# A fused attention and two MLPs in Strassen form: second softmax moved within a round, w_out pieces refilled after three cuts, two token sums on GpSimd

## What was changed

The order of the attention's steps within a round is new: the first softmax comes at slot 1 and not 3, and the second one (back to norm2) at slots 9 to 14 and not 14 to 18. The preparation of w_in (prep) goes to slots 17 to 22 in all rounds. The blocks of w_out are cut in the order 0, 1, 6, 2, 3, 4, 5; the first three are raw blocks, and the buffer is refilled as soon as those three are cut and the four sums are made. Three of the cuts move to the head. Two of the four token sums, mix_y 0 and 3, move from VectorE to GpSimd, with a semaphore for each engine; mix_y 3 moves from a chunk's last slot to the next chunk's first. The wait of the first fold of a chunk is for six sums and not eight. The core of the diff (left out are the names of the semaphores and the final waits):

```diff
@@ -41,6 +41,7 @@
 AT_Y = {"P1": 7, "P2": 10, "P5": 11, "P6": 12, "P3": 13, "P7": 14, "P4": 15}
 NY_W = 7 * CHUNKS
 RING_Y = 8
+MADE_Y = (0, 1, 6, 2, 3, 4, 5)
 
 NF = DF2 // P
 NPAIR = NF // 2
@@ -124,6 +125,8 @@
         put("load_v", 1)
         stage("pack_T", 0)
         stage("scores2", 0, 0), stage("scores2", 0, 1)
+        for n in range(3):
+            put("cut_wy", MADE_Y[n])
         put("mix_wy", 0)
         put("load_q", 1)
         stage("back", 0, 0)
@@ -140,19 +143,19 @@
         for c in range(NB):
             at[PERCHUNK * c + 1].append(("build",))
         if x < B:
-            for slot, name, g in ((0, "scores1", 0), (2, "scores1", 1), (3, "soft1", 0), (3, "soft1", 1),
-                                  (6, "turn1", 0), (6, "recip1", 0), (7, "turn1", 1), (7, "recip1", 1), (8, "pack", 0),
-                                  (10, "pack_T", 0), (11, "scores2", 0), (12, "scores2", 1), (14, "back", 0),
-                                  (15, "exp2", 0), (15, "back", 1), (16, "norm2", 0), (16, "exp2", 1), (16, "back", 2),
-                                  (17, "norm2", 1), (17, "exp2", 2), (18, "norm2", 2), (18, "turn2", 0),
-                                  (19, "turn2", 1), (20, "turn2", 2)):
+            for slot, name, g in ((0, "scores1", 0), (1, "scores1", 1), (1, "soft1", 0), (1, "soft1", 1),
+                                  (3, "turn1", 0), (3, "recip1", 0), (4, "turn1", 1), (4, "recip1", 1), (5, "pack", 0),
+                                  (6, "pack_T", 0), (7, "scores2", 0), (8, "scores2", 1), (9, "back", 0),
+                                  (10, "exp2", 0), (11, "norm2", 0), (11, "back", 1), (12, "exp2", 1),
+                                  (13, "norm2", 1), (13, "back", 2), (13, "turn2", 0), (14, "exp2", 2), (14, "norm2", 2),
+                                  (15, "turn2", 1), (16, "turn2", 2)):
                 at[slot].append((name, x, g))
             if x + 1 < B:
-                at[3].append(("load_pk", x + 1))
-                at[9].append(("load_v", x + 1))
-                at[13].append(("load_q", x + 1))
-            at[20].append(("cut_a", x, 0))
-            at[22].append(("cut_a", x, 1))
+                at[2].append(("load_pk", x + 1))
+                at[6].append(("load_v", x + 1))
+                at[9].append(("load_q", x + 1))
+            at[16].append(("cut_a", x, 0))
+            at[18].append(("cut_a", x, 1))
         else:
             at[6].append(("load_x", 0))
             for k in range(4):
@@ -163,24 +166,21 @@
             at[4].append(("load_wo3", 0))
             for c in range(2):
                 at[8 + 2 * c].append(("cut_wo3", 0, c))
-        if r == 0:
-            at[1].append(("load_w2", 0))
-        if r < B - 1:
-            at[17].append(("load_w2", r + 1))
-        for k, slot in enumerate((5, 6, 7, 9, 11, 13, 15) if r else (10, 11, 12, 13, 15, 19, 20)):
+        at[3].append(("load_w2", r))
+        for k, slot in enumerate((17, 18, 18, 19, 20, 21, 22)):
             at[slot].append(("prep", r, k))
-        at[17 if r else 21].append(("store_w2", r))
+        at[23].append(("store_w2", r))
         if r == 0:
             at[0][:0] = ("turn2", 0, 2), ("cut_a", 0, 1)
-            for n, slot in enumerate((1, 2, 3, 4, 5, 6, 7, 10, 11, 15, 16, 17, 18, 19, 20, 21, 23)):
-                at[slot].append(("cut_wy", n))
-            at[9].append(("load_wy_raw", 1))
-            at[14].insert(0, ("mix_wy", 1))
-            at[19].append(("load_wy_raw", 2))
+            at[2].append(("load_wy_raw", 1))
+            at[16].append(("load_wy_raw", 2))
+            at[14].append(("mix_wy", 1))
             at[22].append(("mix_wy", 2))
+            for n, slot in enumerate((2, 3, 4, 5, 7, 9, 15, 16, 17, 18, 19, 20, 21, 23)):
+                at[slot].append(("cut_wy", 7 * ((n + 3) // 7) + MADE_Y[(n + 3) % 7]))
         if r == 1:
-            for n, slot in enumerate((0, 1, 2, 3)):
-                at[slot].insert(0, ("cut_wy", 17 + n))
+            for n in range(4):
+                at[n].insert(0, ("cut_wy", 14 + MADE_Y[3 + n]))
         return at
 
     def multiply_y(self, g, c):
@@ -203,8 +203,10 @@
         if e == 4:
             self.put("cut_y", g, 0)
         if e == 7:
-            for k in (1, 2, 3):
-                self.put("mix_y", g, k)
+            self.put("mix_y", g, 1)
+            self.put("mix_y", g, 2)
+        if g and e == 0:
+            self.put("mix_y", g - 1, 3)
         if g and e < 3:
             for c in range(2 * e + 1, 2 * e + 3):
                 self.put("cut_y", g - 1, c)
@@ -502,6 +505,10 @@
         def loads_of(i):
 
             return len(range(NY_W + (i - NY_W) % RING_Y, i + 1, RING_Y))
+
+        def made_wy(i):
+
+            return 7 * (i // 7) + MADE_Y.index(i % 7) + 1
 
         def stored_wy(q, i):
 
@@ -643,7 +650,7 @@
                     g, c = args
                     i, product = 7 * g + c, PRODUCTS_Y[c]
                     if i < NY_W:
-                        q.wait_ge("wy_lo", i + 1)
+                        q.wait_ge("wy_lo", made_wy(i))
                     else:
                         q.wait_ge(f"wy_in{i % RING_Y}", 16 * loads_of(i))
                     q.wait_ge("yl", i + 1)
@@ -792,7 +799,7 @@
                     s, = args
                     g, part = s // CHUNK, s % CHUNK // NJ
                     if g and part == 1:
-                        q.wait_ge("mixed_y", 4 * g)
+                        q.wait_ge("mixed_p", 2 * g)
                     elif g:
                         q.wait_ge("product_y", multiplied(g - 1, (0, None, 1, 4)[part]))
                     q.wait_ge("gate_val", 2 * s + 1)
@@ -800,7 +807,8 @@
                                  ).then_inc(sems["tanh"], 1)
                 elif name == "cut_y":
                     g, c = args
-                    q.wait_ge("mixed_y", 4 * g + (1, 3, 2, 3, 4, 4, 3)[c])
+                    q.wait_ge("mixed_d", 2 * g + (0, 2, 1, 2, 1, 0, 2)[c])
+                    q.wait_ge("mixed_p", 2 * g + (1, 0, 1, 0, 2, 2, 0)[c])
                     e.activation(yh[c][:, :, :], y[c][:, :, :], ACT.Copy).then_inc(sems["yh"], 1)
                 elif name == "fold" and args[0] % CHUNKS == 0:
                     g, c = args
@@ -951,16 +959,18 @@
                     q.wait_ge("silu", s + 1)
                     e.scalar_tensor_tensor(yy, yy, 0.5, bank[(j + 1) % NBANK][:, 0:HALF], ALU.mult,
                                            ALU.mult).then_inc(sems["y_ready"], 1)
-                elif name == "mix_y":
+                elif name == "mix_y" and args[1] in (1, 2):
                     g, k = args
                     if g:
-                        q.wait_ge("product_y", multiplied(g - 1, (2, 3, 6, 5)[k]))
-                    q.wait_ge("y_ready", CHUNK * g + (8 if k else 4))
-                    if k in (1, 2):
-                        q.wait_ge("mixed_y", 4 * g + k)
-                    to, of, less = ((2, y12, y[0]), (3, y[4], y[2]), (6, y[1], y[3]), (5, y[4], y12))[k]
+                        q.wait_ge("product_y", multiplied(g - 1, 3 * k))
+                    q.wait_ge("y_ready", CHUNK * g + 8)
+                    if k == 1:
+                        q.wait_ge("mixed_p", 2 * g + 1)
+                    else:
+                        q.wait_ge("mixed_d", 2 * g + 1)
+                    to, of, less = ((3, y[4], y[2]), (6, y[1], y[3]))[k - 1]
                     e.tensor_tensor(y[to][:, :, :], of[:, :, :], less[:, :, :], ALU.subtract
-                                    ).then_inc(sems["mixed_y"], 1)
+                                    ).then_inc(sems["mixed_d"], 1)
                 elif name == "fold":
                     g, c = args
                     first, product = g % CHUNKS == 0, PRODUCTS_Y[c]
@@ -969,7 +979,7 @@
                             m, h = {"P1": (0, 0), "P5": (2, 1), "P6": (0, 1), "P7": (2, 0)}[product]
                             part = x3[place_x3(g // CHUNKS, h)[0]][:, m + d, :]
                             q.wait_ge("product_y", multiplied(g, c, d))
-                            q.wait_ge("sum_y", 8 * g)
+                            q.wait_ge("sum_y", 8 * (g - 1) + (6 if product == "P1" else 8))
                             e.tensor_tensor(part, acc[d if product != "P5" else 2 + d][:, 0:HALF], part, ALU.add
                                             ).then_inc(sems["kept_y"], 1)
                     for d in range(2):
@@ -1082,13 +1092,21 @@
                                     ALU.mult).then_inc(sems["a_ready"], 1)
                 elif name == "cut_wy":
                     i, = args
-                    q.wait_ge("wy_hi", i + 1)
+                    q.wait_ge("wy_hi", made_wy(i))
                     w = wy[i % RING_Y]
                     of = wy_mix[i % RING_Y][:, 1] if 1 < i % 7 < 6 else wy_block(i)
                     if i >= RING_Y:
                         q.wait_ge("product_y", multiplied((i - RING_Y) // 7, (i - RING_Y) % 7))
                         stored_wy(q, i - RING_Y)
```

(17 more changed lines are left out.)

## The computation

```python
def attention(q, k, v, p):                       # 8 batches, 8 heads, 576 tokens, head 64, 32 packing rows
    p_packed = sm_attn(p, k, v)                  # softmax(p k^T / 8) v
    return sm_attn(q, p_packed, p_packed)        # softmax(q pp^T / 8) pp

x = attention(...).reshape(4608, 512)
g = x @ w_gate;  val = x @ w_val                 # 512 -> 1536
x = (g * sigmoid(g) * val) @ w_out               # 1536 -> 512, w_out is what the change fetches and cuts
h = x @ w_in                                     # 512 -> 2048
g = where(h >= 1, h, where(h <= -1, 0, (h + 1)**2 / 4))
out = g @ w_out2                                 # 2048 -> 512
```

## Baseline

| | before |
|---|---|
| measured time, median of 3 (range) | 1555.12 us (1554.88 to 1556.19) |
| the profiled execution's own time | 1555.48 us |
| its span in the trace | 1553.6 us |
| TensorE busy | 1485.1 us (96%) |
| VectorE busy | 812.2 us (52%) |
| ScalarE busy | 783.7 us (50%) |
| GpSimd busy | 734.9 us (47%) |
| TensorE in the chain that ended last | 88% of the span |
| one subtraction of 128x576 on GpSimd (line 1110) | 1446 ns |

### One profiled run, no edit

One profiled execution on the slowest core, in us unless ns is written; L12 is line 12 of the kernel. 1 busy time (PEld: TensorE's weight loads), 2 busy tenths in 40 slices (PEclk: granted clock), 3 DMA queues, 4 the chain that ended last, 5 costly groups with the idle time before them and its releaser, 6 DMA issues.

```text
span 1553.6 us, 26503 instructions
## 1 busy us (share of the span) xinstructions
PE 1485.1 (96%) x10232; PEld 1324.1 (85%) x10232; DVE 812.2 (52%) x1627; ACT 783.7 (50%) x1610; POOL 734.9 (47%) x801
## 2 busy tenths in 40 slices
PE   5786999999999999999999999999999999999999
PEld 3675889798888888889899898888989888889887
DVE  4564667676776766677853352343243334234222
ACT  3452544445354454544445574465465556456444
POOL 1554654655555456555754443434344343434342
PEclk9887999999999999999999999999999999999999
DMA  8836978888888897678665344335426345424331
GB/s 294 279 139 224 328 265 262 255 283 262 274 257 271 260 291 238 213 253 288 204 221 191 115 151 168 114 124 184 134 96 223 96 142 176 141 97 162 117 118 66
DMA packets 162765, 309.76 MB, mean 199 GB/s; under 512 B 14160, under 2 KB 102224, under 8 KB 162640
## 3 DMA queue, kind: packets, MB, share of 16 engines
q0 software_dynamic: 48240, 163.34, 33.1%
q1 hardware_dynamic: 114400, 144.72, 27.4%
HBM read 263.45 MB, written 44.56 MB: 198 GB/s over the span
## 4 chain that ended last, share of the span: by engine, by line
PE 88%; DVE 4%; DMA 2%; issue 2%; ACT 2%; POOL 1%; SPq 1%; DVEq 0%; POOLq 0%; ACTq 0%
PE bank L542 82%; PE bank L626 3%; DMA wy_raw<-w_out 2%; DVE g_lo L942 1%; DVE yl_raw L962 1%; PE bank L556 1%; PE bank L576 1%; POOL yl L1110 1%; PE bank L593 1%; PE bank L565 1%; PE bank L614 0%; DVE x L982 0%; ACT yh L804 0%; DVE a L923 0%; DVE stat L920 0%
## 5 line engine op out<-in xcount | busy, mean ns | idle before, releaser
L1143 POOL TENSOR_TENSOR g3l<-g3l_raw,g3h 128x384 fp32r<-128x384 f32 x192 | 198.7, 1035 | 431.8 <-ACT g3h L862 431.5
L1041 DVE TENSOR_TENSOR total<-bank,kept 128x384 f32<-128x384 f32 x192 | 106.9, 557 | 469.9 <-PE bank L542 243.8
L542 PE MATMUL bank<-yh,wy 128*128 128x288 f32 x1344 | 301.7, 302 | 3.0 <-DVE x L982 2.9
L1110 POOL TENSOR_TENSOR yl<-yl_raw,yh 128x576 fp32r<-128x576 f32 x168 | 239.4, 1446 | 64.1 <-ACT yh L804 64.0
L542 PE MATMUL bank<-a_hi,g_hi 128*128 128x288 f32 x768 | 238.2, 310 | 30.1 <-DVE yl_raw L948 19.5
L542 PEld LDWEIGHTS bank<-yh,wy 128*128 128x128 f32 x1344 | 224.5, 189 | 31.8 <-issue 31.6
L542 PE MATMUL bank<-a_lo,g_hi 128*128 128x288 f32 x768 | 230.9, 301 | 0.0
L542 PE MATMUL bank<-a_hi,g_lo 128*128 128x288 f32 x768 | 230.4, 300 | 0.0
L542 PE MATMUL bank<-wo3h,g3l 128*128 128x512 f32 x576 | 227.9, 396 | 0.0
L542 PE MATMUL bank<-xh,wi_lo 128*128 128x384 f32 x672 | 227.4, 338 | 0.0
L542 PE MATMUL bank<-xh,wi_hi 128*128 128x384 f32 x672 | 227.4, 338 | 0.0
(11 more groups left out here) (99 smaller groups left out, 2581.9 us busy)
## 6 DMA issues: line engine op xcount, KB each, us to landing
wy<-wy_scratch POOLq DMA_DIRECT2D x147, 512.0 KB, 4.9
w_raw<-w_gate SPq DMA_DIRECT2D x48, 512.0 KB, 4.4
w_raw<-w_val SPq DMA_DIRECT2D x48, 512.0 KB, 5.4
wi_hi<-w_scratch POOLq DMA_DIRECT2D x47, 512.0 KB, 4.0
wi_lo<-w_scratch POOLq DMA_DIRECT2D x47, 512.0 KB, 4.7
wi_hi<-w_scratch POOLq DMA_DIRECT2D x47, 384.0 KB, 5.5
wi_lo<-w_scratch POOLq DMA_DIRECT2D x47, 384.0 KB, 6.0
wy_scratch<-wy SPq DMA_DIRECT2D x21, 512.0 KB, 4.0
```

The lines of the kernel that those rows point to most:

```text
L542: done = e.matmul(out, a, b, start=first and c == 0, stop=last and c == n - 1, skip_group_check=again)
L1041: e.tensor_tensor(total[t % 2][:, :], sums[k != 1][:, 0:TT], kept[(0, 2, 1, 3)[k]][:, :], ALU.add).then_inc(sems["sum"], 1)
L1110: e.tensor_tensor(yl[c][:, :, :], y[c][:, :, :], yh[c][:, :, :].bitcast(F32), ALU.subtract).then_inc(sems["yl"], 1)
L1143: e.tensor_tensor(gl[t % GR][:, :], ramp_raw[t % GR][:, :], gh[t % GR][:, :].bitcast(F32), ALU.subtract).then_inc(sems["gl"], 1)
```

## Expected

TensorE, busy for 96% of the span, was taken as the bound; 25 us from the first round and 14 us from the later rounds sum to 39 us, giving 1515 us, with a range of 1496 to 1538 us.

## On the chip

Slower: a run takes 1.4% more time than it did.

The changed kernel takes 1577.49 us (median of 4, 1576.75 to 1578.64) against 1555.07 us before: 1.0139 times the time, 95% interval 1.0125 to 1.0152. It is slower by 22 us, and 1515 us was forecast.

A forecast was written before the change was run, and what follows sets the result against it.

The forecast's parts named there:

- The first round: While w_out's pieces are fetched in the first round: most of TensorE's 21.3 us of waits plus some clock, 25 us won.
- The softmax in the rounds: Around the second softmax, six rounds: about 3.5 us of idle and clock each, 21 us; two thirds won, 14 us.
- GpSimd's two token sums: At chunk starts: GpSimd lags, ScalarE's wait delays tanh; 24 chunks at 2 us would give 1565 us; chance of slower 0.05.
- The stage behind: The later stage, after the gated MLP's: the change does not touch it, so no more is to be had there.

## Afterwards

### Why the prediction was wrong

**The main cause.** The prediction forecast 1515 us and put one piece of the diff at nothing, without a reason: the preparation of w_in goes from early slots of a round to slot 17. There its four sums on VectorE, each reading two operands from SBUF, stand beside a row of GpSimd subtractions that also read SBUF. They take 59.1 us in the whole kernel in place of 13.6, behind them VectorE's folds and gate come late, and TensorE waits 54.3 us for the folds, where it waited 2.9 us. With the preparation alone put back (its fetch and store with it) the sums took 14.5 us and the kernel 1531.3 us in place of 1577.5; with that move alone made in the kernel before, the sums took 25.0 us more and the kernel 26.0 us more. So it is shown both ways. With the preparation left at slot 17 and four subtractions of GpSimd's row replaced by writing zeros, the sums took 13.5 us and the kernel 1513.9 us: the place alone does not hold them, the row beside it does. (In that kernel GpSimd also has less to do, so its time says more than the sums' share.)

**The first round: 25 us forecast, 20.3 us measured.** The wait was read rightly. Refilling the buffer of w_out after three cuts took away the two waits of 13.6 and 6.2 us behind the gate; up to the second round (ScalarE's first fold there) the changed kernel is 20.3 us ahead, and the granted clock in 120 to 140 us is 1.00 where it was 0.69. That the size fits so well is partly luck: with the preparation put back the kernel was 12.5 us ahead there (167.0 us against 179.5), and with the preparation's move alone, made in the kernel before, 5.8 us (173.7; one execution each), so some 6 to 8 us seem to come from a piece that the forecast left out.

**The softmax in the rounds: 14 us forecast.** The forecast took two thirds of the 21 us that TensorE lost there, for a softmax that leaves the crowded chunk boundary and two token sums that leave VectorE. With the preparation back in its place, six rounds take 524.1 us in place of 548.8, a win of 24.7 us, more than the 21 us that the forecast saw; the granted clock in them is 1.00 where it was 0.98. That the rounds had this to give is shown; whether the softmax, the token sums or the fold's earlier start gave it is not, for no run moved one of them alone in a kernel without the hold. In the changed kernel itself the hold turns this into a loss of 27.3 us.

**GpSimd's two token sums: the danger was seen in the wrong place.** The prediction named as its strongest way to slower that GpSimd, with two more sums to make, would lag, and ScalarE would wait for the third sum in every chunk. ScalarE's waits for GpSimd's token sums come to 5.9 us between 160 and 760 us, in 14 waits of at most 0.8 us. The loss goes by VectorE instead: with a token sum of 1.44 us at the head of GpSimd's row, the first sum of the preparation waits for the rest of the row (7.2 us). With the token sums back on VectorE the four sums went in between GpSimd's instructions one by one (6.3 us for the four), and the kernel took 1556.3 us: 21 us of the change's time hang on them. Of the 19.0 us between the two profiled executions 10.1 us lie in the six rounds and 7.0 us behind them.

**The stage behind: "not touched" was wrong for its entry.** The prediction said that the change does not touch the later stage. From ScalarE's first fold of the last round to the end the changed kernel loses 15.5 us, and with the preparation put back it still loses 13.4 us. There VectorE prepares the second MLP's x, again with two SBUF operands, and is held twice. The timeline of the changed kernel, VectorE, then GpSimd:

```profile
742.97 5.58 DVE L1034 TENSOR_TENSOR xl_raw<-x,xl_raw 128x768 f32<-128x768 f32 x1
...
772.05 6.19 DVE L1040 TENSOR_TENSOR xl<-xl_raw,xh 128x768 fp32r<-128x768 f32 x1
```

```profile
742.20 5.54 POOL L1128 TENSOR_TENSOR yl<-yl_raw,yh 128x576 fp32r<-128x576 f32 x4
...
770.53 1.44 POOL L1108 TENSOR_TENSOR yl_raw<-yl_raw,y 128x576 f32<-128x576 f32 x1
771.92 5.49 POOL L1128 TENSOR_TENSOR yl<-yl_raw,yh 128x576 fp32r<-128x576 f32 x4
```

Both lines have a median of 0.95 us; the first, a subtraction of x's blocks, took 5.58 us beside GpSimd's four cuts, and the second, a cut of x, 6.19 us behind GpSimd's token sum and four cuts. TensorE waited 4.6 us after the one and 4.8 us after the other, and its granted clock from 735 to 785 us was 0.84 to 0.88, where it was 1.00 in the same steps before. Before, the two took at most 1.14 and 1.27 us; with the token sums back on VectorE 1.01 and 2.5 us, and the loss there was 8.5 us. So about 7 us of the 15.5 go with the token sums; how the rest divides is not shown, for no run put back the sums and the preparation together.

**What stays open.** Why a held VectorE instruction sometimes gets in behind one GpSimd instruction and sometimes only behind five is not settled. Nor is why the holds with the preparation at slot 20 (40.8 us of sums in all, 1531.8 us of time) cost TensorE so little; there the first sum takes 2.4 us in six rounds and not 7.23 us.

### What to carry to other kernels

Before a step moves, look at what the other engine does beside its new place: here a VectorE instruction with two operands in SBUF was held for 7.23 us by a row of GpSimd subtractions without a gap, so look for such rows. In a profile the sign is one instruction whose median is many times that of its twins of the same shape and that ends where GpSimd's row ends. Price every moved step of a diff, the small ones too: of eight instructions of 0.42 us six became instructions of 7.23 us.

### What was not expected of the hardware

VectorE's hold isn't bounded by one GpSimd instruction: five in a row, 1.4 us each, went ahead of a sum of 0.42 us, while with the two token sums back on VectorE the same sums took 1.50 to 1.62 us each, about one GpSimd instruction. A reduction that reads the same data as one operand of twice the length took 0.70 us beside the same row and wasn't held at all.
